# Two fp32 layer norm tiles and eight groups of attention probabilities turned through DRAM and VectorE

## The diff under test

The last eight groups (16 to 23) of probabilities are no longer turned by TensorE. `prob` is widened from 120 to 128 columns with zeros in the last eight; SyncE stores a group to DRAM (256 KB), waits for the store, reads it back in four transfers of 32-row squares, and VectorE's `transpose` turns each square into `probT` (`p_swap`). ScalarE's copy is gone for these groups, and their values come one step later (steps 6 to 13 in place of 5 to 12). Layer norm tiles 4 and 5 take the same kind of trip, by ScalarE's queue, and `ln_swap` writes them to SBUF in place of PSUM; they are centred at steps 7 and 9 and turned at 10 and 11. Tiles 6 and 7 are still turned by TensorE, at steps 14 and 15 in place of 12 and 13. The load of `w_theta` and its splitting come two steps and one step later. Output tiles 0 and 7, that took the trip through DRAM, are turned by TensorE.

```diff
@@ -51,6 +51,7 @@
     GROUPS = QT // GROUP
     QB = GROUP // 2
     N_GROUPS = PAIRS * GROUPS
+    LEAD_GROUPS = N_GROUPS // B
     ST = S // P
     TT = B * ST
     FT = F // P
@@ -65,9 +66,12 @@
     tok_split = nc.dram_tensor("tok_split", [ST, P, 2 * 2 * ST * P], F32, kind="Internal").ap()
-    ln_split = nc.dram_tensor("ln_split", [CT, P, D], F32, kind="Internal").ap()
+    ln_split = nc.dram_tensor("ln_split", [2 * CT, P, D], F32, kind="Internal").ap()
     x2_split = nc.dram_tensor("x2_split", [TT, P, D], F32, kind="Internal").ap()
     u_split = nc.dram_tensor("u_split", [TT - 1, P, D], F32, kind="Internal").ap()
+    PT = LEAD_GROUPS + 4
+    p_split = nc.dram_tensor("p_split", [N_GROUPS - PT, P, GROUP * P], F32, kind="Internal").ap()
     base = nc.sbuf_base + (-nc.sbuf_base) % 64
@@ -125,10 +129,12 @@
     g_row = at("g_row", [P, D], F32, XT + 73728)
     ln_a = at("ln_a", [P, 2, D], F32, XT + 75776)
     ln_lead = at("ln_lead", [P, CT, D], F32, XT + 16384)
-    prob = at("prob", [P, 2, GROUP, SCOLS], F32, XT + 79872)
-    ln_sq = at("ln_sq", [P, D], F32, LOW + 5 * 2048)
+    prob = at("prob", [P, 2, GROUP, P], F32, XT + 79872)
+    p_sq = [at(f"p_sq{i}", [P, GROUP * P], F32, 26112 + 12288 + 2048 * i) for i in range(2)]
+    ln_sq = [at("ln_sq0", [P, D], F32, 26112 + 6144), at("ln_sq1", [P, D], F32, LOW + 5 * 2048)]
+    ln_flat = [at(f"ln_flat{i}", [P, D], F32, 26112 + 8192 + 2048 * i) for i in range(2)]
     x2_sq = [at("x2_sq0", [P, D], F32, LOW + 4 * 2048), at("x2_sq1", [P, D], F32, XT + 73728)]
     x2_sq += [at(f"x2_sq{i}", [P, D], F32, XT + 16384 + 2048 * (i - 1)) for i in range(2, 5)]
     u_sq = at("u_sq", [P, D], F32, XT + 16384)
@@ -189,6 +195,7 @@
     abs_done, trig_done, z_done = sem("abs_done"), sem("trig_done"), sem("z_done")
     zs_hi, zs_lo = sem("zs_hi"), sem("zs_lo")
+    p_out, p_back, p_swapped = sem("p_out"), [sem(f"p_back{i}") for i in range(2)], sem("p_swapped")
     ln_out, ln_back, x2_out, x2_back = sem("ln_out"), sem("ln_back"), sem("x2_out"), sem("x2_back")
     x2_late = [sem(f"x2_late{i}") for i in range(CT - 1)]
     u_out, u_back = sem("u_out"), sem("u_back")
@@ -219,7 +226,8 @@
     LEAD = N_GROUPS // B
     TURNED = LEAD + GROUPS
-    LN_STEPS = {9: CT, 10: CT + 1, 12: CT + 2, 13: CT + 3}
+    LN_CENTRES = {7: CT, 9: CT + 1, 12: CT + 2, 13: CT + 3}
+    LN_STEPS = {10: CT, 11: CT + 1, 14: CT + 2, 15: CT + 3}
     def beside(s):
@@ -231,9 +239,19 @@
     SCALED_AT = {0: LEAD // GROUPS + 1, 2: LEAD // GROUPS + 2, 5: LEAD // GROUPS + 3}
+    def turned_at(s):
+        return LEAD - 1 + s if LEAD - 1 + s < PT else None
     def valued_at(s):
-        return LEAD - 1 + s if LEAD - 1 + s < N_GROUPS else None
+        if turned_at(s) is not None:
+            return turned_at(s)
+        return LEAD - 2 + s if PT <= LEAD - 2 + s < N_GROUPS else None
+    def value_step(n):
+        return n - LEAD + (1 if n < PT else 2)
     def w1_of(m):
@@ -275,7 +293,7 @@
     def by_trip(t):
-        return t < TT and t not in (CT, 2 * CT)
+        return t < TT and t % CT != 0 and t != 2 * CT - 1
     def trips_before(t):
@@ -288,6 +306,18 @@
     def square(tile, sj):
         return tile[SQUARE * sj:SQUARE * (sj + 1), :].rearrange("p (k ti c) -> p k ti c", k=KD, c=SQUARE)
+    def ln_trip(n):
+        return n >= CT and n not in (CT + 2, CT + 3)
+    def ln_before(n):
+        return sum(ln_trip(a) for a in range(n))
+    def ln_turned_to(n):
+        return ln_flat[n % 2] if ln_trip(n) and n < 2 * CT else ln_bank(n)
     def ln_buf(n):
@@ -452,21 +482,35 @@
             def trip_x2(s):
                 c, q = s // FT, s % FT // BODY
-                if c == 1 and s % BODY == 1:
-                    store_x2(q)
-                    reload_x2(q)
-                if c == 2 and s % BODY == 3 and q < CT - 1:
-                    store_x2(CT + q + 1)
-                if c == 2 and s % BODY == 0 and q >= 1:
-                    reload_x2(CT + q)
+                t = CT * (c - 1) + q
+                if c == 1 and by_trip(t) and s % BODY == 1:
+                    store_x2(t)
+                    reload_x2(t)
+                if c == 2 and by_trip(t + 1) and s % BODY == 3 and q < CT - 1:
+                    store_x2(t + 1)
+                if c == 2 and by_trip(t) and s % BODY == 0:
+                    reload_x2(t)
+            def trip_p(n):
+                sp.wait_ge(exp_done, n + 1)
+                sp.dma_start(p_split[n - PT], prob[:, n % 2].rearrange("p e k -> p (e k)")).then_inc(p_out, 16)
+                sp.wait_ge(mm1_done, 3)
+                if n >= PT + 2:
+                    sp.wait_ge(p_swapped, n - PT - 1)
+                sp.wait_ge(p_out, 16 * (n - PT + 1))
+                for sj in range(P // SQUARE):
+                    sp.dma_start(square(p_sq[n % 2], sj), squares(p_split[n - PT])[sj]).then_inc(p_back[n % 2], 16)
             for s in range(5, 2 * FT):
                 load_w(s + 2, s % 2)
                 trip_x2(s)
-                if s == 5:
+                if PT <= LEAD + s - 1 < N_GROUPS:
+                    trip_p(LEAD + s - 1)
+                if s == 6:
                     place_means(6)
                     place_means(7)
-                if s == 12:
+                if s == 14:
                     sp.wait_ge(pv_done, N_GROUPS)
                     sp.dma_start(th_raw[:, :, :], theta_v).then_inc(theta_in, 16)
@@ -656,9 +700,11 @@
                     block_means(3, 1, steps)
                 if r == 0 and i > CT and i - CT - 1 < ST:
                     z_low(i - CT - 1)
-                if s == FT - 1:
+                if s == FT:
                     pool.wait_ge(th_hi, 1)
+                    pool.wait_ge(xT_lo, 2 * CT)
+                    pool.wait_ge(p_swapped, N_GROUPS - PT)
                     pool.tensor_tensor(th[:, 1], th_raw[:, :, :], th[:, 0].bitcast(F32), ALU.subtract).then_inc(th_lo, 1)
                 if r == 3 and c >= 1:
                     rotate(i - CT)
@@ -704,9 +750,11 @@
                 act.wait_ge(lowest, GROUP * n + GROUP)
                 if n >= 2:
-                    act.wait_ge(p_turned, n - 1)
+                    act.wait_ge(p_turned, min(n - 1, PT))
+                if n >= PT + 2:
+                    act.wait_ge(p_out, 16 * (n - PT - 1))
                 for e in range(GROUP):
-                    last = act.activation(prob[:, n % 2, e], low[:, n % 2, e], ACT.Exp, scale=-1.0,
+                    last = act.activation(prob[:, n % 2, e, 0:SCOLS], low[:, n % 2, e], ACT.Exp, scale=-1.0,
                                           bias=row_low[:, n % 2, e:e + 1])
                 last.then_inc(exp_done, 1)
@@ -754,7 +802,7 @@
                 if c >= 2:
                     act.wait_ge(mm1_done, FT * (c - 1))
                 act.activation(xT[:, c % 2, 0, :, bass.ds(q * P, P)],
-                               ln_bank(n)[:, :].rearrange("p (k n) -> p k n", k=KD), ACT.Copy).then_inc(xT_hi, 1)
+                               ln_turned_to(n)[:, :].rearrange("p (k n) -> p k n", k=KD), ACT.Copy).then_inc(xT_hi, 1)
             def x2T_high(t):
                 act.wait_ge(x2_turned, t + 1)
@@ -797,6 +845,22 @@
                     act.wait_ge(mm2_done, s - 1)
                 act.activation(hs[:, s % 2, 0], h_bank(s)[:, :], ACT.Relu).then_inc(h_hi, 1)
+            def store_ln(n):
+                act.wait_ge(ln_centred, n + 1)
+                act.dma_start(ln_split[ln_before(n)], ln_buf(n)).then_inc(ln_out, 16)
+            def reload_ln(n):
+                if n == CT:
+                    act.wait_ge(q_swapped, N_GROUPS - TURNED)
+                elif n == 2 * CT:
+                    act.wait_ge(x2_done, 1)
+                act.wait_ge(ln_turned, n)
+                act.wait_ge(ln_out, 16 * (ln_before(n) + 1))
+                for sj in range(P // SQUARE):
+                    act.dma_start(square(ln_sq[n // CT - 1], sj), squares(ln_split[ln_before(n)])[sj]).then_inc(ln_back, 16)
             xT_high(2, 2, 0)
             xT_high(3, 3, 0)
             w_high(2, 2)
@@ -807,8 +871,8 @@
                 if s == 1:
                     relu_high(s)
                     w_high(s + 2, (s + 2) % 4)
-                if valued_at(s) is not None:
-                    keep_p(valued_at(s))
+                if turned_at(s) is not None:
+                    keep_p(turned_at(s))
                 if s >= 2:
                     relu_high(s)
                 if s in SCALED_AT:
@@ -819,8 +883,13 @@
                     exponent(beside(s))
                 if s >= 2:
                     w_high(s + 2, (s + 2) % 4)
-                if s == FT - 2:
+                if s - 1 in LN_CENTRES and ln_trip(LN_CENTRES[s - 1]):
+                    reload_ln(LN_CENTRES[s - 1])
+                if s in LN_CENTRES and ln_trip(LN_CENTRES[s]):
+                    store_ln(LN_CENTRES[s])
+                if s == FT - 1:
                     act.wait_ge(theta_in, 16)
+                    act.wait_ge(ln_turned, 2 * CT)
```

(68 more changed lines are left out.)

## The computation

```python
# 1. attention: q, k, v are (2, 8, 768, 64); block 32, window 16
k_sum, v_sum = k.reshape(B, H, 24, 32, D).max(3), v.reshape(B, H, 24, 32, D).mean(3)
scores_l = where(|i - j| < 16, q @ k.T / sqrt(D), -1e9)
scores_s = q @ k_sum.T / sqrt(D) + log(32)
a = exp(s - max(s)) of concat([scores_l, scores_s]);  a = a / (a.sum(-1) + 1e-9)
x = (a @ concat([v, v_sum])) as (2, 768, 512)
# 2. channel MLP
xn = (x - mean(x)) / sqrt(var(x) + 1e-6) * g_ln
x = x + relu(xn @ w_ch1) @ w_ch2              # 512 -> 2048 -> 512
# 3. rotation, token mixing, channels
theta = x @ w_theta
y = w_tok_r @ (x * cos(theta)) + w_tok_i @ (x * sin(theta))   # over 768 tokens
u = x + y
out = u + relu(u @ w_ch)
```

## Where the time went without the edit

| | |
|---|---|
| median of 3 runs | 517.75 us (516.19 to 519.42) |
| the profiled execution, its own time | 521.49 us |
| its span in the trace | 519.7 us |
| granted TensorE clock, mean share of full | 0.997 |
| TensorE matmul busy | 506.5 us (97%) |
| TensorE weight load busy | 412.3 us (79%) |
| VectorE busy | 254.8 us (49%) |
| ScalarE busy | 202.6 us (39%) |
| GpSimd busy | 221.2 us (43%) |
| chain that ended last, by engine | PE 80%, DVE 7%, DMA 6% |
| DMA moved | 90.30 MB, mean 174 GB/s |

### Profiler output for the unedited kernel

How to read it: one execution, slowest core, us unless ns; L and a number is a source line. 1 busy time by engine, 2 the same in 40 slices (tenths; PEclk the granted TensorE clock), 3 DMA queues, 4 the chain that set the end, 5 groups by cost and what they waited for, 6 DMA issues and landing times.

```text
span 519.7 us, 9072 instructions
## 1 busy us (share of the span) xinstructions
PE 506.5 (97%) x3428; PEld 412.3 (79%) x3428; DVE 254.8 (49%) x611; ACT 202.6 (39%) x394; POOL 221.2 (43%) x186
## 2 busy tenths in 40 slices
PE   7998999999999999999999999999999999999997
PEld 6777877777778788878777888788888888788886
DVE  3788734436352444545456666573436541832223
ACT  1778554455445235352535455453322120500000
POOL 3115552832345748584848587664504111000000
PEclk9899999999999999999999999999999999999999
DMA  9977979442223454353456999997647755776661
GB/s 175 180 170 157 214 141 232 77 130 82 80 84 128 130 148 140 104 141 102 141 135 144 284 277 297 250 295 272 256 106 227 195 173 158 226 251 202 191 209 45
DMA packets 189059, 90.30 MB, mean 174 GB/s; under 512 B 148120, under 2 KB 172952, under 8 KB 187288
## 3 DMA queue, kind: packets, MB, share of 16 engines
q1 hardware_dynamic: 174754, 75.28, 56.9%
q10 hardware_dynamic: 13462, 11.82, 7.4%
q0 software_dynamic: 800, 2.62, 1.3%
HBM read 70.12 MB, written 19.14 MB: 172 GB/s over the span
## 4 chain that ended last, share of the span: by engine, by line
PE 80%; DVE 7%; DMA 6%; issue 2%; SPq 2%; ACTq 1%; ACT 1%; POOL 1%; POOLq 0%; DVEq 0%
PE bank L915 69%; PE bank L989 3%; PE bank L1025 3%; DMA ln_sq<-ln_split 2%; PE bank L1004 2%; DMA tokT<-tok_split 1%; DMA qk_nat<-in_q 1%; ACTq L852 1%; DVE x L1481 1%; PE bank L952 1%; DVE turn_r L1436 1%; PE bank L921 1%; SPq L381 1%; DVE hs L1501 1%; DMA w_raw<-in_moe_w_ch 1%
## 5 line engine op out<-in xcount | busy, mean ns | idle before, releaser
L915 PE MATMUL bank<-w2s,hs 128*128 128x512 f32 x576 | 144.2, 396 | 1.7 <-DVE hs L1501 1.7
L915 PE MATMUL bank<-xT,w1s 128*128 128x512 f32 (+1 forms) x588 | 139.4, 383 | 0.0
L915 PEld LDWEIGHTS bank<-w2s,hs 128*128 128x128 f32 x576 | 105.8, 188 | 25.6 <-DVE hs L1501 3.6
L915 PEld LDWEIGHTS bank<-xT,w1s 128*128 128x128 f32 x588 | 106.6, 188 | 20.9 <-DVE xT L1415 0.2
L613 POOL TENSOR_TENSOR w1s<-w_raw,w1s 128x512 fp32r<-128x512 f32 x47 | 62.7, 1334 | 113.2 <-ACT w2s L745 113.1
L915 PE MATMUL bank<-zs,tokT 128*128 128x512 f32 x432 | 100.7, 390 | 0.2 <-DMA tokT<-tok_split 0.2
L915 PEld LDWEIGHTS bank<-zs,tokT 128*128 128x128 f32 x432 | 80.8, 188 | 18.1 <-DMA tokT<-tok_split 1.0
L615 POOL TENSOR_TENSOR w2s<-w_raw,w2s 128x512 fp32r<-128x512 f32 x48 | 68.9, 1436 | 0.0
L1501 DVE SCALAR_TENSOR_TENSOR hs<-bank,hs 128x512 fp32r<-128x512 f32 x48 | 33.0, 688 | 72.2 <-ACT hs L798 72.2
L798 ACT ACTIVATE hs<-bank 128x512 fp32r<-128x512 f32 x48 | 28.6, 595 | 60.0 <-PE bank L915 60.0
L669 POOL DMA_DIRECT2D out<-y_out x10 | 5.8, 578 | 96.8 <-DVE y_out L1552 96.8
(11 more groups left out here) (118 smaller groups left out, 538.1 us busy)
## 6 DMA issues: line engine op xcount, KB each, us to landing
w_raw<-in_moe_w_ch SPq DMA_DIRECT2D x96, 256.0 KB, 3.3
tokT<-tok_split SPq DMA_DIRECT2D x12, 1536.0 KB, 7.2
tok_split<-tokT ACTq DMA_DIRECT2D x12, 768.0 KB, 5.1
u_split<-u SPq DMA_DIRECT2D x11, 256.0 KB, 2.2
u_sq<-u_split SPq DMA_DIRECT2D x44, 64.0 KB, 2.4
vwin<-in_v SPq DMA_DIRECT2D x15, 176.0 KB
x_split<-x SPq DMA_DIRECT2D x10, 256.0 KB, 3.4
x_sq<-x_split SPq DMA_DIRECT2D x40, 64.0 KB, 3.8
```

What stands on the lines that cost most here:

```text
L915: mm = pe.matmul(dst, lhs(a), rhs(b), start=first and i == 0, stop=last and i == 2)
```

## On the chip

Change in run time: +1.8%.

The changed kernel takes 527.4 us (median of 4 runs, 525.35 to 530.11) against 518.02 us before; the ratio is 1.0183, with a 95% interval of 1.0147 to 1.0218. It is slower by about 9.5 us. Every ratio here is worked out from the fast runs alone, so it can differ by up to 0.4% from the ratio of two medians. The span in the trace went from 519.7 to 526.4 us, by 6.7 only: the trace of before is of an execution of 521.5 us, 3.5 above its median, and TensorE's granted clock was 0.91 in its first 20 us, against 1.00 in the trace after.

The account below looks back on a forecast made before the run. TensorE was taken to bound the kernel in the first chunk's steps. Removed transposes (-4.6 us), waits for the swap (+1.8) and relu delays (+0.6) summed to -2.2 us, or 515.5 us, range 512.3 to 519.5.

Parts of the forecast that it names:

- What was removed: On TensorE in the first chunk: eight groups' four transposes each, 0.58 us a group, go away, -4.6 us.
- The swap behind the low part of the hidden slice: On VectorE: values wait for the swap; just in time in steps with scores, 1.8 us for steps 12 and 13.
- The sum: Forecast for the whole kernel: -4.6 + 1.8 + 0.6 = -2.2 us, or 515.5 us.
- the way to the other side: SyncE's queue, 7.0 us in a 7.1 us step, falls behind, every group's squares late: 522 us; slower by over 1%: 0.18.
- Layer norm trips on ScalarE: ScalarE's reload issues for two layer norm tiles delay the next step's relu and swap, 0.3 us in each of two steps.

## Review

### Why the prediction was wrong

The measured outcome is 527.4 us, 1.8% slower, where 515.5 us was forecast, with no change beyond 1% as the likeliest outcome. The main cause is that the eight groups' trips through DRAM stand in order on SyncE's queue with the weight loads and the block means, so that their squares came back too late and TensorE waited for them, up to 3.9 us in a step and, with the waits that the layer norm trips added, 9.9 us in all. With all probabilities turned by TensorE again and the rest of the change kept, the kernel took 520.6 us (1.0014 of before); with the stores alone moved from SyncE to ScalarE, it took 520.4 us (1.0032 of before), against 1.0183 for the changed kernel. The rest of the change costs nothing measurable by itself.

**What was removed: right in kind, a little too large.** The forecast took 4.6 us for eight groups' transposes, from the 0.58 us of their weight loads. An undisturbed step got shorter by 7.69 - 7.20 = 0.49 us, 3.9 us for eight. Layer norm tiles 4 and 5, which leave TensorE, gave back about 0.9 us in the first chunk, and the forecast set them against the two output tiles that come to it later.

**The swap behind the low part of the hidden slice: right.** VectorE turns the squares (the swap) after it has worked out the low part of the hidden slice. The forecast had the values just in time in steps with scores and 0.9 us late in each of steps 12 and 13. With the stores on ScalarE and the layer norm tiles back on TensorE, these two waits of 0.67 us each are all that is left, 1.3 us in place of 1.8.

**The step that failed: SyncE's queue.** The sum gave it no cost. It was named only as the way to the other side: 7.0 us of work in a step of 7.1 us. What it cost is some 7 us, the difference between the changed kernel and the one with the stores on ScalarE. The way was seen rightly, its size and its shape were not. The store's landing of 3.4 us was right as a median, but single ones took 2.6 to 5.1 us. The weight issues took 1.2 to 1.3 us with the gaps between them where 0.9 was put down, so a trip and the weights filled 7.2 to 7.5 us of a step of 7.20. And other work stands on the queue in bursts that the sum left out: the loads of `v` ahead of the first trip, and the four placements of block means, which the diff moves from step 5 to step 6, between two trips, and which take 3.4 us of issue. A queue with no slack does not catch up. It was not every group's squares that came late, as the forecast had it for this case, but those behind a burst. The store of group 18 was issued 7.0 us after its exponentials had ended, and TensorE waited 3.9 us at step 8 for that group's squares; step 6 waited 1.5 us. With the block means moved to GpSimd the wait at step 8 was gone and the kernel took 524.3 us. A load that fills 99% of a step, by medians, should have been priced as a lag, not as a coincidence.

**Layer norm trips on ScalarE: the mechanism was named, its size was off.** The forecast put 0.3 us on each of two steps for relu held up behind reload issues. In the changed kernel that came to 0.4 us in all: relu of step 11 started 0.1 us after tile 5's reload issues had ended, and no wait followed those of tile 4. With the stores on ScalarE too, relu of step 11 started 0.1 us after the last reload issue had ended, and the waits were 1.0 and 2.7 us. In the changed kernel itself the larger cost was 3.4 us at step 12, by another way: the squares of tile 5 landed 5.4 us after the last of their issues began, VectorE waited for them with the next group's row minima behind, and the exponentials, the weight splitting and relu all followed late. With tiles 4 and 5 turned by TensorE this wait fell to 0.67 us. With no probability trips beside them, the same layer norm trips left TensorE one wait of 0.4 us for late exponentials and the kernel took 1.0014 of before, so it is the two together that cost it.

**The clock: not in the forecast.** After the two long waits TensorE ran at half its clock for a while. The granted clock was 0.50 from 121 to 123 us, behind the wait of 3.9 us, and from 155 to 157, behind that of 3.4; in the kernel before it was 1.00 from 84 to 164 us. After the first of them the same 16 products took 1.14 us in place of 0.69. Together the clock lacked 3.4 us there, so the waits' 9.9 us cost 13.3. Less 3.9 and 0.9 us of transposes and 0.3 us of a wait that is gone, that is the 8.2 us by which the stretch of the first chunk grew. The Trainium skill's page "TensorE: Matmul & The Clock Gate", section "What's actually happening", says that an array left idle goes back to 1.2 GHz, half its rate; the trace agrees, with 0.50 of full behind the two longest waits and 1.00 behind the others, the longest of them 1.8 us.

**Not the cause: small pieces.** The Trainium skill's page "DMA: Bandwidth & Descriptors", section "Specifications", puts full rate at transfers of 512 bytes and more, and the squares move in pieces of 128. The trace agrees in direction: with whole rows of 2 KB in their place a landing took 1.9 us where it took 2.4. But with them the kernel still took 526.9 us, with 8.2 of the 9.9 us of waits. And with the squares kept and only the stores moved to ScalarE, it took 520.4. A small share of the loss may lie in the pieces, but not the main part.

**What stays open.** With the stores on ScalarE and the layer norm tiles on TensorE, the first chunk is 2.4 us shorter than before, but the whole is 1.0032 of before (0.9990 to 1.0074). Scatter alone hardly hides a gain: among runs at full clock its median is 517.2 us and that of the kernel before 516.6. In the two traces 1.5 us are given back after the first chunk; about 0.9 of them may be the two output tiles that TensorE now turns, and 0.6 are longer waits. That would leave a gain of 0.9 us, which the medians do not show. With the layer norm tiles on TensorE and the stores left on SyncE, the first chunk got 3.6 us shorter in the trace, but the kernel took 529.3 us; there a later wait of 2.5 us before a theta ran into a lower clock. Why it was longer than the 1.2 us of before was not tried. Why single landings of a store took up to 5.1 us is open too.

### What to carry to other kernels

Work taken from the engine that sets the time is only a gain if what replaces it arrives in time every time. Count each in-order queue that carries the replacement like an engine: issue times, the landings it waits for, and everything that already stands on it, bursts included, against the length of a step. If the sum comes near the step, move the store to the engine that makes the data, or the unrelated copies elsewhere, before the trip is made.

### What was not expected of the hardware

- A wait for a landing on the queue that issues is the dearest part of a trip: in the changed kernel SyncE spent 24.9 us in eight such waits (longest 4.5 us), more than on the reload issues, 8 x 2.6 = 21 us. With the stores on ScalarE it still spent 23.2 us in them, but the store no longer stood behind them.
- The issue of a reload of 64 KB in squares held the issuing queue for about 0.65 us, and that of 32 whole rows for 0.43 us in most groups.
- One wait before the theta of output tile 6 can cost more than itself. The twelve products behind it took 3.02 us in the kernel before (after a wait of 1.18 us) and in the changed one (1.77 us), with the clock at 1.00. They took 4.53 us with layer norm tiles 4 and 5 on TensorE (2.46 us) and 4.61 us with the block means on GpSimd (1.78 us), where the clock fell to 0.50. So waits of the same length, 1.77 and 1.78 us, went both ways.
